# Sixty idle turns on the tensor engine, and a later fetch of the second expert's weights

**Trace summary.** The page is one execution under the profiler, slowest core; times in us unless marked ns, Lnnn a source line. Parts: engine busy times, 40 slices in busy tenths (PEclk is TensorE's granted clock), DMA queues, the critical chain, the costliest instruction groups (busy, mean ns, idle before and its releaser), DMA issues.

```text
span 592.6 us, 9915 instructions
## 1 busy us (share of the span) xinstructions
PE 551.7 (93%) x3312; PEld 400.6 (68%) x3313; DVE 360.0 (61%) x651; ACT 269.1 (45%) x472; POOL 134.3 (23%) x133
## 2 busy tenths in 40 slices
PE   3599999999999999999999992899999999999995
PEld 1486666666666666655554440899999999999994
DVE  5577777777777776666992530266555556665551
ACT  2376666666656666664323210243333334433330
POOL 1906353544545360000000071000010000000100
PEclk9999999999999999999999997799999999999998
DMA  8743141405060106005950078113554183836551
GB/s 329 237 126 129 46 168 38 178 21 193 3 213 1 55 1 196 2 0 207 284 169 0 2 220 294 37 36 139 198 187 168 47 270 113 279 141 206 192 158 47
DMA packets 34427, 78.96 MB, mean 133 GB/s; under 512 B 4787, under 2 KB 6871, under 8 KB 34392
## 3 DMA queue, kind: packets, MB, share of 16 engines
q1 hardware_dynamic: 29560, 67.48, 34.5%
q0 software_dynamic: 2240, 6.31, 2.8%
q10 hardware_dynamic: 2592, 4.74, 2.4%
HBM read 63.52 MB, written 12.88 MB: 129 GB/s over the span
## 4 chain that ended last, share of the span: by engine, by line
PE 89%; DMA 3%; DVE 3%; issue 2%; ACT 1%; POOL 0%; SPq 0%; POOLq 0%; DVEq 0%; ACTq 0%
PE sq L909 20%; PE pv L773 12%; PE misc L755 12%; PE pv L921 5%; PE pv L922 5%; PE pv L926 5%; PE sq L841 4%; PE sq L828 4%; PE st L828 3%; PE sq L746 3%; PE st L841 3%; PE sq L747 3%; PE st L746 2%; PE st L747 2%; PE misc L899 1%
## 5 line engine op out<-in xcount | busy, mean ns | idle before, releaser
L909 PEld LDWEIGHTS sq<-rowsT,w_sb 128*128 128x128 f32 x1024 | 118.5, 194 | 2.6 <-DVE rowsT L1171 1.3
L909 PE MATMUL sq<-rowsT,w_sb 128*128 128x128 f32 x1024 | 118.8, 278 | 0.9 <-DVE rowsT L1171 0.9
L755 PEld LDWEIGHTS misc<-ident,prob 128*128 128x128 f32 x576 | 62.1, 142 | 55.0 <-ACT prob L580 45.5
L580 ACT ACTIVATE prob<-prob,row_min 128x768 f32<-128x768 f32 x96 | 89.2, 929 | 8.5 <-DVE prob L1016 8.5
L755 PE MATMUL misc<-ident,prob 128*128 128x128 f32 x576 | 84.6, 283 | 0.3 <-DVE probT L1023 0.2
L773 PE MATMUL pv<-probT,v_tok 128*64 128x384 f32 x384 | 82.3, 509 | 0.8 <-ACT probT L572 0.7
L1023 DVE COPY probT<-misc 128x384 f32<-128x384 f32 x96 | 53.4, 556 | 45.2 <-PE misc L755 44.1
L572 ACT ACTIVATE probT<-misc 128x384 f32<-128x384 f32 x96 | 47.0, 489 | 71.3 <-PE misc L755 71.2
L671 ACT ACTIVATE hidden_hi<-sq 128x512 fp32r<-128x512 f32 x32 | 19.1, 597 | 129.7 <-PE sq L909 129.7
L1097 DVE TENSOR_TENSOR w_lo<-w_in,w_hi 128x1024 fp32r<-128x1024 f32 x64 | 74.3, 1220 | 4.3 <-ACT w_hi L640 4.1
L640 ACT ACTIVATE w_hi<-w_in 128x1024 fp32r<-128x1024 f32 x64 | 62.7, 1048 | 13.1 <-DMA w_in<-in_w 5.3
(11 more groups left out here) (163 smaller groups left out, 757.5 us busy)
## 6 DMA issues: line engine op xcount, KB each, us to landing
w_in<-in_w SPq DMA_DIRECT2D x32, 512.0 KB, 4.6
w_sb<-in_w SPq DMA_DIRECT2D x32, 512.0 KB, 3.5
qk<-in_qkT SPq DMA_DIRECT2D x8, 768.0 KB, 4.7
qq<-in_qqT SPq DMA_DIRECT2D x8, 768.0 KB, 5.9
kk<-in_kkT SPq DMA_DIRECT2D x8, 768.0 KB, 7.3
scattered<-blank SPq DMA_DIRECT2D x21, 257.0 KB, 7.2
rows_in<-scattered ACTq DMA_DIRECT2D x18, 257.0 KB, 3.7
v_tok<-in_v SPq DMA_DIRECT2D x16, 192.0 KB, 2.6
```

The source lines that it names most:

```text
L580: act.activation(p[:, :], p[:, :], ACT.Exp, scale=-1.0, bias=row_min[:, u % KEPT_MIN:u % KEPT_MIN + 1], accum_out=sums[k % 2][:, j:j + 1]) ...
L755: mm = pe.transpose(misc[:, g, cols(j)], prob[u % KEPT][:, cols(3 * g + j)], ident[:, :])
L909: mm = pe.matmul(banks[f // 4][:, (f % 4) * P:(f % 4 + 1) * P], w1_sb[r][:, c, f * P:(f + 1) * P], rowsT[:, c, :], start=(c == 0), stop=(c ...
```

**Timings so far.**

| what | value |
|---|---|
| median of 3 runs (lowest to highest) | 593.97 us (593.71 to 595.03) |
| the profiled execution's own time, and its span | 594.32 us, 592.6 us |
| PE busy, share of the span | 551.7 us, 93% |
| last matmul of the twelfth tile ends | 358.70 us |
| fetch of `w2` of the second expert, first issue | 345.25 us |
| fetch of `w1` of the second expert, first issue | 358.73 us |
| load of the second block of rows: last issue ends, first use of it | 372.57 us, 374.91 us |
| load of a block of rows (257 KB), median from issue to landing | 3.7 us |

**Reference program.**

```python
x = attn_out.reshape(B, S, H * D)               # B 2, S 768, H * D 512
y = gate(x) * (x @ w_val) @ w_out               # MoE1, gate: sigmoid of a causal convolution
for b in range(B):                              # MoE2: every token goes to one expert e
    for s in range(S):
        e = fresh_e or the expert of the token before
        out[b, s] = p[e] * (relu(y[b, s] @ w1[e]) @ w2[e])   # w1 512x1024, w2 1024x512
```

**Patch.** Between the last tile of MoE1 and the turn of the first block's rows, TensorE turns the identity 60 times into PSUM bank 7, which nobody reads afterwards. SyncE now waits for all twelve tiles and for the first block of rows (`rows_here`) before it fetches the second expert's weights, and fetches `w1` before `w2`.

```diff
+IDLE_TURNS = 60
...
             sp.dma_start(expert_rows[:, :], expert_line[:, :]).then_inc(rows_of_line, 16)
+
+            sp.wait_ge(y_ready, TT)
             sp.wait_ge(lo_split, PARTS)
+            sp.wait_ge(rows_here, 16)
+            load_w1(1, 1)
             load_w2(1)
-            sp.wait_ge(y_ready, TT)
-            load_w1(1, 1)
             sp.wait_ge(control_ready, 1)
...
+            for _ in range(IDLE_TURNS):
+                pe.transpose(banks[7][:, 0:P], ident[:, :], ident[:, :])
             turn_rows(0)
             experts(pe, lambda e, r, first: None, block_of)
```

**Estimate beforehand.** TensorE was taken as the chain from the first expert matmul on: matmuls starting 5.9 us earlier and 2.1 us shorter sum to 8.0 us, against a stall of 0 to 2 us. Forecast 586.0 us, range 584.2 to 588.8.

**Effect.** The kernel now needs 1.2% less time.

| | median | lowest to highest |
|---|---|---|
| before | 594.07 us | 593.71 to 595.03 (4 runs) |
| after | 587.18 us | 586.87 to 587.78 (4 runs) |

The ratio is 0.9881 (95% interval 0.9868 to 0.9894): 6.9 us faster by the medians. The profiled execution took 587.78 us, the slowest of the four, with a span of 586.1 us against 592.6.

What follows compares the result with a forecast made beforehand.

Steps and rivals of the forecast that it cites:

- The scatter lands 2.8 us after its issue: After MoE1's last tile: the twelfth scatter, like a same-size store on a free DMA, lands near 362.4, not 366.6.
- The load of rows takes 2.7 to 3.7 us: Load of the first rows, after the twelfth scatter: 2.7 us to its median of 3.7, rows here between 365.2 and 366.2.
- 60 turns take 6.7 us and delay next to nothing: TensorE's pause before the first rows: turns of about 0.11 us each, 6.7 in all, ending at 365.4.
- The clock stays up: TensorE's pause before the first expert: with the 60 turns the granted clock does not fall, as it did before (0.79).
- Turn and copy of the rows take 1.4 us, and not the 2.1 of before: Between the rows' arrival and the first expert matmul: four turns and the copy take about 1.4 us; matmuls start near 367.1.
- The first 64 matmuls take 2.1 us less: First expert block on TensorE: the matmuls take 7.14 us like the next block's, not 9.20, so 2.1 us shorter.
- A stall of 0 to 2 us in block 1, since the second expert's weights come late: Block 1's second half, near 388: block 0's scaling comes some 4 us late, w2's split ending near 385; stall 0 to 2 us.
- The way to slower, turns at half clock: TensorE's pause: turns at 0.27 us each would end near 375, kernel about 598 us; chance of slower 0.03.

**Why the prediction was right, and where it was too large.**

The prediction said 586.0 us with a range of 584.2 to 588.8, and 8.0 us gained; measured were 587.18 us and 6.9. The way and the mechanism were right, the sum 1.1 us too large.

The main cause: the 2.1 MB of the second expert's `w1` were fetched in the very moment in which the kernel waited for two small transfers, the twelfth scatter (the last tile's rows, written to DRAM in the order of the experts) and the load of the first 128 of these rows. With the weights behind them the scatter lands in 3.40 us, not 6.98, and the load in 2.71, not 4.29. With that order alone, and without the 60 turns (TensorE's transposes of the identity, which fill its pause), the kernel took 589.60 us against 594.52 of the kernel before beside it: 4.9 of the 6.9 us. With the turns and `w2` fetched early, one wait decided: with `w1` fetched behind the first rows the kernel took 587.42 us, with `w1` fetched early 594.51. So it was `w1`, and the fetch of `w2` did not matter.

The Trainium skill (DMA: Bandwidth & Descriptors, "Queues, rings and completion order") says that each DMA engine takes turns, packet by packet, between the queues that have work for it. The trace agrees as far as it goes: scatter, rows and weights are on three different queues, and the two small transfers slowed down beside the weights (6.98 against 3.40 us) without being shut out. The order of the packets is not seen in it, and whether the engines' turns alone or also the memory behind them made the delay, no run separates.

Point by point:

- *The scatter lands 2.8 us after its issue.* Nearly: 3.40 us, and 3.17 to 3.32 in two experiments. The price was read from a store of one block's output; the scatter takes 0.6 us longer.
- *The load of rows takes 2.7 to 3.7 us.* Right, at the lower end: 2.71. (The 2.7 counts from the start of the second block's issue; from the end of its last issue, 372.57, to its first use, 374.91, it is 2.3.) The sum had used the middle, 0.5 us more, so the errors in the two transfers nearly cancelled, and that was luck.
- *60 turns take 6.7 us and delay next to nothing.* Right: 6.71 us, ending 0.6 us ahead of the rows.
- *The clock stays up.* Right: granted 1.00 (2.4 GHz) throughout, where before it stood at 0.50 (1.2 GHz) when the first matmuls began:

```profile
372.00:374.00 2.00, 1.13 (x5) 0.96 (x5) 0.69 (x1) 0.00 (x0) 0.00 (x0) 0.50 0.32 65
```

With the weights late and no turns the first 64 matmuls took 9.43 us, with the turns 7.41. The turns were worth about 2.2 us on top of the new order (589.60 us without them; beside it 587.42 with them and `w1` alone moved), but 60 of them were worth nothing by themselves: with the weights fetched early, as before, and 60 turns the kernel took 594.51 against 594.52, with the rows coming at 370.5, when the clock had fallen.

- *Turn and copy of the rows take 1.4 us, and not the 2.1 of before.* This is the step that failed. Between the landing of the rows and the first matmul TensorE turns the rows in four instructions and VectorE copies them; at full clock this was to be 0.7 us shorter. Measured were 1.99 us (366.32 to 368.31). The turns did run faster, 0.67 us and not 1.10, but the time came back as a wait behind the copy, 0.55 us. TensorE's queue reads two numbers of the first expert between the turn and the first matmul, and that is what sets this distance: with those reads put ahead of the turn, the first matmul started 1.44 us after the first turn and not 1.94. In the trace of before the wait behind the copy is 0.13 us, since the slow turns had covered the reads:

```profile
371.09 1.10 PE misc L899 x4
...
372.22 0.70 DVE rowsT L1171
...
372.92 0.13 issue
```

The whole is nearly the same at either clock: 1.96 us from the first turn to the first matmul before, 1.94 after.

- *The first 64 matmuls take 2.1 us less.* 1.79: the price of 7.14 us is that of a block that follows straight upon another; the first one, after a wait, takes 7.41 even at full clock.
- *A stall of 0 to 2 us in block 1, since the second expert's weights come late.* None. The first block's result was scaled 3.7 us after its matmuls, as forecast, but that was soon enough, and block followed block at 13.19 us, as before.
- *The way to slower, turns at half clock.* It did not come about: the 60 turns took 6.71 us at a granted clock of 1.00, and even 130 in a row took 14.19 us, 0.11 each.

In the two profiled executions the gain was 6.5 us, 1.5 under the forecast: 0.6 are the distance from rows to matmul, 0.3 the first 64 matmuls, 0.5 the scatter's later issue, which has nothing to do with the change, and 0.1 is left of the two transfers.

One thing stays open. With the weights fetched early, as before, and 105 turns, three executions of ten gained 2 us and seven nothing, at a lower mean clock (0.991 to 0.994 against 0.996 or 0.997). With 130 turns all ten kept the clock, and the median was 593.53 us against 594.79. Both would fit rows that arrive at varying moments while they share the DMA engines with the weights, but that is not shown: no profile of one of the seven exists.

**What to carry to other kernels.**

Where a chain waits for a small transfer, look at what else is on the DMA engines in that moment: a prefetch that nobody needs soon belongs behind it, and the block times show how late it may come. Filling a pause of TensorE paid here where the filling ended 0.6 us ahead of the data, and not where it ended 5.7 us ahead; work its length out from the pause that is left after the other change, not from the one in the old trace. A faster step on a chain can uncover a wait of the engine's own queue, so price such a stretch as a whole and see what else lies in it.

**What the runs showed of the hardware that was not expected.**

TensorE's reads of two numbers cost about 0.5 us when they stand between a short turn and the first matmul (0.55 us of "issue", 0.04 with the reads ahead); in the kernel with 130 turns, where the rows were there before the turns ended, nothing of it was seen (0.04). Turns of an identity alone kept the granted clock at 1.00 for 14.19 us. And with the weights fetched early ten executions spread over 3.6 us with 105 turns, and over 1.3 with 130, which outlast the transfers.
